# A Strassen step in the first product of a dense mixture of experts, with the token combinations kept in DRAM

**Trace summary.** One profiled execution on the slowest core, in us unless ns is written; L12 is line 12 of the kernel. 1 busy time (PEld: TensorE's weight loads), 2 busy tenths in 40 slices (PEclk: granted clock), 3 DMA queues, 4 the chain that ended last, 5 costly groups with the idle time before them and its releaser, 6 DMA issues.

```text
span 2104.1 us, 29960 instructions
## 1 busy us (share of the span) xinstructions
PE 2083.0 (99%) x11677; PEld 1911.6 (91%) x11677; DVE 732.5 (35%) x1225; ACT 500.1 (24%) x920; POOL 0.8 (0%) x7
## 2 busy tenths in 40 slices
PE   7999999999999999999999999999999999999999
PEld 6989999998888899999999999999999999999998
DVE  6545454443223622432242224222422232233222
ACT  4323343242112211311121112111311121122111
POOL 0000000000000000000000000000000000000000
PEclk9999999999999999999999999999999999999999
DMA  5111120011001100100020002000200020010000
GB/s 186 61 47 46 51 66 1 0 40 41 1 0 35 46 1 0 55 26 1 0 76 5 0 0 80 0 0 0 80 0 0 15 64 0 0 41 34 16 30 30
DMA packets 33907, 61.81 MB, mean 29 GB/s; under 512 B 4144, under 2 KB 4144, under 8 KB 33840
## 3 DMA queue, kind: packets, MB, share of 16 engines
q1 hardware_dynamic: 33840, 60.85, 9.2%
HBM read 56.12 MB, written 4.72 MB: 29 GB/s over the span
## 4 chain that ended last, share of the span: by engine, by line
PE 98%; DVE 0%; DMA 0%; issue 0%; SPq 0%; ACT 0%; ACTq 0%
PE ps L396 48%; PE ps L433 38%; PE ps L417 10%; PE ps L335 1%; PE ps L356 1%; PE ps L452 0%; PE ps L342 0%; DMA x<-in_w_out 0%; DMA attention<-in_k 0%; SPq L176 0%; PE ps L461 0%; SPq L207 0%; PE ps L485 0%; DVE w_dn_lo L774 0%; PE ps L524 0%
## 5 line engine op out<-in xcount | busy, mean ns | idle before, releaser
L396 PE MATMUL ps<-xs_hi,w_up_hi 128*128 128x384 f32 x1920 | 650.7, 339 | 1.1 <-issue 1.1
L396 PE MATMUL ps<-xs_hi,w_up_lo 128*128 128x384 f32 x1920 | 647.5, 337 | 0.0
L396 PE MATMUL ps<-xs_lo,w_up_hi 128*128 128x384 f32 x1920 | 645.1, 336 | 0.0
L885 DVE SCALAR_TENSOR_TENSOR hid_lo<-ps,hid_hi 128x384 fp32r<-128x384 f32 x384 | 213.6, 556 | 930.8 <-ACT hid_hi L633 930.8
L633 ACT ACTIVATE hid_hi<-ps 128x384 fp32r<-128x384 f32 x384 | 189.0, 492 | 1297.2 <-PE ps L396 1297.2
L433 PE MATMUL ps<-w_dn_hi,hid_lo 128*128 128x512 f32 x1152 | 455.8, 396 | 0.0
L433 PE MATMUL ps<-w_dn_lo,hid_hi 128*128 128x512 f32 x1152 | 455.0, 395 | 0.0
L433 PE MATMUL ps<-w_dn_hi,hid_hi 128*128 128x512 f32 x1152 | 448.7, 389 | 0.0
L396 PEld LDWEIGHTS ps<-xs_hi,w_up_hi 128*128 128x128 f32 x1920 | 361.1, 188 | 21.1 <-issue 1.3
L396 PEld LDWEIGHTS ps<-xs_lo,w_up_hi 128*128 128x128 f32 x1920 | 360.9, 188 | 16.6
L396 PEld LDWEIGHTS ps<-xs_hi,w_up_lo 128*128 128x128 f32 x1920 | 360.6, 188 | 0.0
(11 more groups left out here) (87 smaller groups left out, 900.0 us busy)
## 6 DMA issues: line engine op xcount, KB each, us to landing
raw_up<-in_w SPq DMA_DIRECT2D x64, 256.0 KB, 2.7
raw_dn<-in_w SPq DMA_DIRECT2D x64, 256.0 KB, 2.6
out<-x_or_acc SPq DMA_DIRECT2D x18, 256.0 KB, 2.1
attention<-in_q SPq DMA_DIRECT2D x17, 256.0 KB, 2.7
attention<-in_k SPq DMA_DIRECT2D x17, 256.0 KB, 3.6
attention<-in_v SPq DMA_DIRECT2D x17, 256.0 KB, 3.7
raw_up<-in_w_in SPq DMA_DIRECT2D x10, 256.0 KB, 2.8
raw_dn<-in_w_out SPq DMA_DIRECT2D x10, 256.0 KB, 2.7
```

The costliest lines, as they stand in the source:

```text
L396: last = nc.tensor.matmul(o, w_up[w][:, j, c, :], xs[x][:, par, c, :], start=(c == 0 and n == 0), stop=(c == DC - 1 and n == 2))
L885: nc.vector.scalar_tensor_tensor(out=hid[1][:, slot, :], in0=bank, scalar=0.0, in1=hi, op0=ALU.max, op1=ALU.subtract).then_inc(hid_ready, 1)
```

**Starting point.**

| | before |
|---|---|
| time, median of 3 | 2107.55 us (2103.8 to 2110.13) |
| profiled execution: its span | 2104.1 us |
| TensorE busy | 2083.0 us (99%), 11,677 matmuls |
| VectorE busy | 732.5 us (35%) |
| ScalarE busy | 500.1 us (24%) |
| DMA | 61.81 MB, mean 29 GB/s |
| chain of waits that ended last | TensorE 98% of the span: L396 48%, L433 38%, L417 10% |
| mean granted TensorE clock | 0.998 |

**Computes.**

```python
q, k, v: (4, 8, 576, 64)                 # attention within chunks of 64 rows
scores = q_c @ k_c.T / sqrt(64); attn = softmax(scores); x = attn @ v_c     # x: (2304, 512)
r = maximum(x @ w_in, 0); x = (s * r * r + b) @ w_out                      # w_in (512, 2048)
logits = x @ w_gate; P = exp(logits - logits.max())
for _ in range(8):
    P /= P.sum(1, keepdims=True) + 1e-9
    P /= P.sum(0, keepdims=True) + 1e-9
    P *= 2304 / 8
for e in range(8):                       # every token goes through every expert
    h = maximum(x @ w1[e], 0)            # w1[e] (512, 1024)
    out += P[:, e:e+1] * (h @ w2[e])     # w2[e] (1024, 512)
```

**Change tried.** The first product of an expert is taken over 2x2 blocks. Tokens now come in three tiles of 768 (two halves of 384), the input features in two halves of 256, and the hidden columns in four pairs of 128 and 128. For a pair, seven products of sums and differences of blocks stand in place of eight block products, each of two chunks of 128 features, so six matmuls of 384 columns. One (tile, pair) is a `period`: 7 products (42 matmuls of 384 columns) alternate with 6 `sums`, the second product of the period before (36 matmuls of 512 columns). An expert has 12 periods.

VectorE adds the products up to the blocks c11, c22, c21 and c12, and ScalarE copies the first one out of PSUM; four blocks of a period go through relu and split as before. The seven token combinations of each tile are made and split once, in `fold`, during the dense layer's second half and the first expert's first periods. They are stored to DRAM, and each expert loads each of them again (768 KB each, 7 for each tile). They have one buffer each, so that a combination's load waits for the last product of the tile before that uses it. The weight combinations are made by `pair_mix` for each pair and expert; a pair's weights are split in pieces of 768 and 1,024 columns. The second product has as many matmuls as before, in six PSUM banks instead of three, taken out once for each tile of 768.

The normalisation of the gate moves into the first expert's periods 4 to 11. Buffers are placed by hand in one slab of SBUF.

The core of the diff:

```diff
+ETILES = TOKENS // EXPERTS_TILE
+PAIRS = 4
+PRODUCTS = 7
+SUMS = 6
+HALF = DC // 2 * P
+SPREAD = HALF // P * TILE
+STAGES = 3
+STEPS = 8
+SUM_ORDER = (3, 4, 5, 0, 1, 2)
...
+B22, B11, B21, T1, T2, T3, T4 = range(7)
+WEIGHT_OF = (B11, T2, B21, T3, T1, T4, B22)
+PRODUCT_OF_STEP = (0, 2, None, 5, 4, 1, 6, 3)
...
+        def x_of(idx):
+            return xf[:, idx] if idx < 3 else xe[:, (0, 2, 1, 3)[idx - 3]]
...
+        def bank_a(p):
+            return ps[:, p % 2, 0:TILE]
+        def bank_b(p):
+            return ps[:, 1 - p % 2, 0:TILE]
...
+            def put_out(kk, step):
+                n = STEPS * kk + step
+                sp.wait_ge(fold_ready, n + 1)
+                sp.dma_start(folded_out[kk, PRODUCT_OF_STEP[step]],
+                             stage[:, fold_at(n)].rearrange("p x n -> p (x n)").bitcast(F32)).then_inc(fold_out[fold_at(n)], 16)
+            def load_x_first(t, idx):
+                n = product_step(t, idx)
+                sp.wait_ge(fold_out[fold_at(n)], fold_outs(n))
+                sp.dma_start(x_of(idx).rearrange("p x n -> p (x n)").bitcast(F32), folded_out[t, idx]).then_inc(x_loaded[idx], 16)
+            def load_x(e, t, idx):
+                sp.wait_ge(product_done, PRODUCTS * (period_no(e, t, 0) - 1) + idx + 1)
+                if isinstance(e, int) and e == 0:
+                    load_x_first(t, idx)
+                else:
+                    sp.dma_start(x_of(idx).rearrange("p x n -> p (x n)").bitcast(F32), folded_out[t, idx]).then_inc(
+                        x_loaded[idx], 16)
...
+                last = isinstance(e, int) and e == E - 1
+                if not (isinstance(e, int) and e == 0):
+                    load_pair_dn(e, 3)
+                if not last:
+                    load_pair_up(e + 1, 0)
+                    load_pair_dn(e + 1, 0)
+                for idx in range(PRODUCTS):
+                    load_x(e, 1, idx)
+                if last:
+                    store(0)
+                for idx in range(PRODUCTS):
+                    load_x(e, 2, idx)
+                if last:
+                    store(1)
+                    store(2)
+                    return
+                load_pair_up(e + 1, 1)
+                load_pair_up(e + 1, 2)
+                load_pair_dn(e + 1, 1)
+                for idx in range(PRODUCTS):
+                    load_x(e + 1, 0, idx)
+                load_pair_up(e + 1, 3)
+                load_pair_dn(e + 1, 2)
...
+        def pair_up_due(e, t, p):
+            if first_expert(e) and t == 0:
+                return {0: (0, 2), 2: (0, 3)}.get(p)
+            if t == 0 and p == 1:
+                return e, 3
+            if t == 2 and p > 0 and not last_expert(e):
+                return e + 1, p - 1
+            return None
+        def pair_dn_due(e, t, p):
+            if first_expert(e) and t == 0:
+                return {1: (0, 1), 2: (0, 2), 3: (0, 3)}.get(p)
+            if t == 0 and p in (1, 2):
+                return e, p + 1
+            if t == 2 and p > 1 and not last_expert(e):
+                return e + 1, p - 2
+            return None
+        def fold_steps_dense(u, t, j):
+            if u != 1:
+                return None
+            if t == 3:
+                return 0, j
+            if t == 4:
+                return {0: (1, 0), 1: (1, 1), 3: (1, 2), 4: (1, 3)}.get(j)
+            if t == 5:
+                return {0: (1, 4), 1: (1, 5), 2: (1, 6), 3: (1, 7), 4: (2, 0), 5: (2, 1)}.get(j)
+            return None
...
+            def product(e, t, p, idx, bank, begins, ends):
+                g = period_no(e, t, p)
+                if p == 0:
+                    pe.wait_ge(x_loaded[idx], 16 * (ETILES * e + t + 1))
+                for c in range(2):
+                    for n, (w, x) in enumerate(((0, 0), (0, 1), (1, 0))):
+                        last = nc.tensor.matmul(
+                            bank, w_pair[p][w][:, WEIGHT_OF[idx], c * P:(c + 1) * P],
+                            x_of(idx)[:, x, c * TILE:(c + 1) * TILE],
+                            start=(begins and c == 0 and n == 0), stop=(ends and c == 1 and n == 2),
+                            skip_group_check=True)
+                last.then_inc(product_done, 1)
+            def sums(e, t, p, n):
+                pt = t if p else t - 1
+                pe_, pt = (e, pt) if pt >= 0 else (e - 1, ETILES - 1)
+                pp = (p - 1) % PAIRS
+                g = period_no(pe_, pt, pp)
+                kk = SUM_ORDER[n]
+                if n == 0:
+                    if pt == 0:
+                        pe.wait_ge(pair_dn_ready, pair_no(pe_, pp) + 1)
+                    pe.wait_ge(block_ready, 4 * g + 3)
+                if n == 3:
+                    pe.wait_ge(block_ready, 4 * g + 4)
...
+                cols_of = slice(kk % TC * P, kk % TC * P + P)
+                for s_ in range(2):
+                    if kk < TC:
+                        h = [c11(pp % 2, x) if s_ else c12(x) for x in range(2)]
+                    else:
+                        h = [c21(x) if s_ else c22(x) for x in range(2)]
+                    for m, (x, w) in enumerate(((0, 0), (0, 1), (1, 0))):
+                        last = nc.tensor.matmul(ps[:, 2 + kk, :], h[x][:, cols_of], w_dn[w][:, 2 * pp + s_, :],
+                                                start=(pp == 0 and s_ == 0 and m == 0),
+                                                stop=(pp == PAIRS - 1 and s_ == 1 and m == 2))
+                last.then_inc(sum_done, 1)
...
+            def period(e, t, p):
+                g = period_no(e, t, p)
+                a, bb = bank_a(p), bank_b(p)
+                at_start = first_expert(e) and t == 0 and p == 0
+                after_start = first_expert(e) and t == 0 and p == 1
+                if t == 0:
+                    pe.wait_ge(pair_ready, 2 * pair_no(e, p) + 2)
+                if at_start:
+                    pe.wait_ge(relu_made, FC * DENSE * TILES)
+                else:
+                    pe.wait_ge(c21_made, g)
+                small_read(e, t, p)
+                product(e, t, p, 0, a, True, False)
+                if after_start:
+                    logits(TILES - 1)
+                between(e, t, p, 0)
+                if not at_start:
+                    pe.wait_ge(c12_made, g)
+                product(e, t, p, 1, bb, True, False)
+                if at_start:
+                    turn_logits(TILES - 2)
+                if after_start:
+                    turn_logits(TILES - 1)
+                between(e, t, p, 1)
+                pe.wait_ge(p1_made, g + 1)
+                product(e, t, p, 2, a, False, True)
+                between(e, t, p, 2)
+                pe.wait_ge(u2_made, g + 1)
+                product(e, t, p, 3, bb, False, False)
+                between(e, t, p, 3)
+                pe.wait_ge(block_ready, 4 * g + 1)
+                product(e, t, p, 4, a, True, False)
+                between(e, t, p, 4)
+                pe.wait_ge(u3_made, g + 1)
+                product(e, t, p, 5, bb, False, True)
+                between(e, t, p, 5)
+                small_before_p3(e, t, p)
+                pe.wait_ge(c22_made, g + 1)
+                product(e, t, p, 6, a, False, True)
...
+                nc.scalar.activation(p1_or_c21[:, :], a, ACT.Copy).then_inc(p1_made, 1)
...
+                act.wait_ge(product_done, PRODUCTS * g + 3)
+                if at_start:
+                    act.wait_ge(hid_ready, FC * DENSE * TILES)
+                nc.scalar.activation(c11(p % 2, 0), a, ACT.Relu).then_inc(block_hi_made, 1)
...
+                act.wait_ge(c22_made, g + 1)
+                nc.scalar.activation(c22(0), u3_or_c22[:, :], ACT.Relu).then_inc(block_hi_made, 1)
...
+                if dn_due:
+                    pair_dn_hi(*dn_due)
+                act.wait_ge(c21_made, g + 1)
+                nc.scalar.activation(c21(0), p1_or_c21[:, :], ACT.Relu).then_inc(block_hi_made, 1)
...
+            def pair_mix(e, p):
+                n = pair_no(e, p)
+                mx = mixed_first if first_expert(e) else mixed
+                w = raw_up[:, :, :].rearrange("p s (h n) -> p (s h) n", h=2)
+                dve.wait_ge(pair_up_loaded, 16 * (n + 1))
+                nc.vector.tensor_tensor(mx[:, 0, :], w[:, 0], w[:, 2], ALU.subtract).then_inc(t1_made, 1)
+                nc.vector.tensor_tensor(mx[:, 2, :], w[:, 1], w[:, 0], ALU.subtract)
+                dve.wait_ge(t1_made, n + 1)
+                nc.vector.tensor_tensor(mx[:, 1, :], w[:, 1], mx[:, 0, :], ALU.subtract).then_inc(t2_made, 1)
+                dve.wait_ge(t2_made, n + 1)
+                nc.vector.tensor_tensor(mx[:, 3, :], w[:, 3], mx[:, 1, :], ALU.subtract).then_inc(t_made, 1)
+            def pair_up_lo(e, p, part):
+                n = pair_no(e, p)
+                dve.wait_ge(pair_hi_made, 2 * n + part + 1)
+                if part == 0:
+                    src = raw_up[:, :, :].rearrange("p s n -> p (s n)")[:, HALF:]
...
```

(187 more changed lines are left out.)

575 lines of the change are left out of this document (371 added, 204 removed).

**Estimate beforehand.** The prediction took TensorE to bound the kernel: 2107.6 us, less 101 us for 576 matmuls saved, plus 10 us for queued reloads, folds and first periods, gave 2017 us, with a range of 2006 to 2042 us.

**Outcome.** Run time went down by 3.5%.

The changed kernel takes 2032.38 us (median of 4 runs, 2031.44 to 2035.06) against 2108.12 us before, a ratio of 0.9648 with a 95% interval of 0.9636 to 0.9660. The profiled execution spans 2031.0 us, 73.1 us less than the one before.

The account below looks back on a forecast made before the run.

Parts of the forecast that it names:

- TensorE sets the time: Whole kernel: TensorE is busy 99% of the span; eight experts lose 576 matmuls of 0.175 us, 101 us.
- VectorE keeps up in a steady period: Each period: VectorE's added work holds it about 10 us of the 15.7 us that a period lasts.
- c21, has at least 0.5 us to spare: Each period, tightest link: c21's add must end within 2.4 us, with at least 0.5 us to spare.
- The way that was named for a slower kernel: Every period: late c21 or c22, 1.3 us in each of 96 periods, 125 us, giving 2142 us; slower had chance 0.03.
- A reload of a token combination has a whole period to arrive and fits: Each period: a 786 KB reload takes 2.1 to 2.3 us and is needed a whole period later.
- the reloads of tile 1 stand behind weights once: First expert: tile 1's loads queue behind weights ready only at the end of period 3, about 5 us.
- Folds (making and splitting the token combinations) and first periods: Dense layer and first periods: 24 operations of 0.95 us, more on an already busy ScalarE; perhaps 5 us more.
- The cost that the range was widened for: Steady periods: small waits for c21 or c22 taken as likelier than large ones, so the range leans upward, 2006 to 2042 us.

**Why the prediction was right in direction and low by 15 us.**

The main cause of the measured gain is the number of matmuls. An expert has 504 matmuls of 384 columns in its first product instead of 576. Within an undisturbed expert TensorE is busy without a gap in both kernels (200.9 of 200.9 us before, 187.8 of 187.8 after), and an expert shrank from 201.0 to 187.8 us. With an eighth product put back in every period, and all of the change's other work left in, the kernel took 2131.64 us, 99.3 us more than the changed one and 1.1% more than before.

The prediction was 2017 us with a range of 2006 to 2042; measured were 2032.38 us. Step by step:

- **TensorE sets the time, and 576 matmuls at 0.175 us are worth 101 us.** Right: 99.3 us by the eighth product, 105.6 us by the length of the experts. The second figure is higher because an expert with eight products is 0.8 us shorter than one of before.
- **VectorE keeps up in a steady period; the block that the next period needs first, c21, has at least 0.5 us to spare.** Right. VectorE's busy time per expert rose from 60.5 to 96.1 us of 188, and no wait for VectorE or ScalarE is listed in experts 2 to 8. In the period at 1330 us c21's add ends at 1340.99 us and the product that needs it starts at 1342.66, 1.7 us later. The way that was named for a slower kernel, 1.3 us lost in every period, did not occur.
- **A reload of a token combination has a whole period to arrive and fits.** Right. It landed 4.7 to 5.0 us after its issue in the median, where 2.1 to 2.3 us had been estimated for the transfer, and a period is 15.64 us. A period with the DMA engines 87% busy and one at 20% are equally long, and so are the periods of a kernel without any reload.
- **In the first expert the reloads of tile 1 stand behind weights once, 5 us.** The mechanism was right, the size short: TensorE waited 4.6 us, the granted clock then fell to 0.50 (half clock), and together this cost 6.9 us, which is what moving that one load of weights behind the reloads took off the first expert.
- **Folds (making and splitting the token combinations) and first periods, 5 us more.** This is the term of the sum that failed most. From the dense layer's second half to the end of the second expert 23.6 us are lost against a gain of 13.2 us per expert, not 10, with the reload's 6.9 among them. The last six of the 24 folds, which stand in the first expert, cost 7.6 us alone: with 8 columns for 768 in them that expert took 202.4 us for 210.0. The prediction counted 24 operations of 0.95 us on VectorE; there are 24 differences and 12 sums of 0.95 us. Above all, it is their place that counts: such a fold is three operations that alternate between VectorE and ScalarE, 2.7 us, and VectorE's program has them ahead of the adds that TensorE waits for. Some 9 us of the loss remain when the folds are thin and the load is moved. Of these 5.4 us are idle time of TensorE, at the gate's logits above all, and the rest matmuls that ran longer; no run took these apart.
- **Not in the sum at all: the loop over experts.** Each of its four jumps back stops TensorE for up to 2.0 us, and one was followed by half clock, 9.1 us together. With the loop written out the kernel took 2025.67 us and the experts' excess was gone. Transfers that the profile calls instruction, one in 25 us or so elsewhere, follow each other every 5 to 8 us around each jump. This agrees with the Trainium skill, "Runtime: NRT & Kernel Launch", section "Instruction fetch mechanics", which says that a taken branch to code outside the fetched pages makes the engine wait for a DMA of the target. The kernel before jumps back too, from a body of 672 matmuls instead of 936: its experts show no stop, and no such transfer is seen from 1120 to 1900 us. So a trace of the kernel before could not show this cost; it came with the longer body. At what length it begins was not measured.

With these three costs taken out (the folds thin, the load moved, the loop written out) the kernel took 2010.5 us. Its results are not those of the reference, as the thin folds leave data out, so this is a measure of the costs and no kernel to use. The cost that the range was widened for, small waits in steady periods, is not there; what was missing lay at the edges, where the stages meet and where the loop turns. That 2032 us still lay in the range is owed to its width and not to its reason.

**What to carry to other kernels.**

When TensorE is full and the removed work is its own, the count of matmuls times their pace in the profile is a good forecast, and steady periods can be checked by the slack of each add. Then cost the transitions apart: list, in the order of each queue, what stands ahead of the operation that TensorE waits for, with its hand-overs between engines and not its busy time alone, and look for a load that waits for a free buffer ahead of loads that are already due. A loop whose body has grown can have a price for each turn that the shorter one did not have. Judge a change of a few us by the stage in the profile: moving one load took 6.9 us off the first expert here, and the median of the whole fell by 1.8.

**What the runs showed of the hardware.**

- A jump back costs more when the DMA engines are full: four stops of 7.0 us in total with 768 KB loads in flight, 2.0 us without them, with the same code for the engines that compute. Written out there is none. Three 16 KB packets of instructions were seen within 14 us around such a jump at 1452 us, one around the same expert's turn with the loop written out. That the stop is the wait for such a packet among the data is inferred; which packet ends a stop is not shown.
- A single wait of 4.6 us costs half as much again: the granted clock stood at 0.50 after it, and a product took 2.26 us instead of 1.04. Whether a stop is followed by half clock varies between executions: those of the loop were once in the changed kernel and twice with thin folds and with the load moved.
- Reloading from DRAM at 305 GB/s through a period of 15.64 us took nothing measurable from TensorE beside it. VectorE's commonest operation took 558 ns on average in experts 3 to 6 with the reloads and 559 without, a relu on ScalarE 525 ns in both.
